# Splitting the second layer's weights on VectorE and ScalarE instead of GpSimd, and a new order of small copies in the layer behind it

## The chip, the cores and the metric

The kernel runs on one core of a Trainium2 chip. The metric is the device time of one execution in microseconds (us). TensorE (PE in the rows) multiplies, VectorE (DVE) and ScalarE (ACT) work element by element and can read TensorE's accumulators, GpSimd (POOL) works element by element on the on-chip memory alone, and SyncE (SP) issues the transfers. Each engine runs its own instructions in order and waits for others by semaphores.

## What is computed

Sliding-window attention over 2 x 768 tokens with 8 heads of 64, then two feed-forward layers over the 1536 tokens, all in float32. The part of the reference that the change touches is the first product of the second layer (`x @ w_in`, 512 to 1024) and what stands around it:

```python
def _moe_ref(x, w_in, w_out):              # first layer: 512 -> 2048 -> 512
    h = np.maximum(x @ w_in, 0.0)
    return (h * h @ w_out).astype(np.float32)

def _moe2_ref(x, w_in, w_out, g_ln):       # second layer: 512 -> 1024 -> 512
    h = x @ w_in
    e = np.exp(h - np.max(h, axis=-1, keepdims=True))
    sm = e / (np.sum(e, axis=-1, keepdims=True) + 1e-09)
    solu = h * sm
    mu = np.mean(solu, axis=-1, keepdims=True)
    var = np.mean((solu - mu) ** 2, axis=-1, keepdims=True)
    ln = (solu - mu) / np.sqrt(var + 1e-06) * g_ln
    return (ln @ w_out).astype(np.float32)
```

## The kernel before

Every float32 product is made of three faster ones. A matrix is split into a high part (a copy rounded to the type fp32r) and a low part (the matrix less its high part, rounded the same way), and TensorE adds high by high, high by low and low by high. So each operand needs one copy for `..._hi` and one subtraction for `..._lo` before a matmul can use it.

**First layer.** The tokens go through in three tiles of 512 (`t` = 0, 1, 2; `LAST1` is 2), and each tile through 16 chunks of 128 of the 2048 hidden columns (`FC1` is 16). On TensorE a chunk is `hidden(t, j)` (12 matmuls, L1245) and `project(t, j)` (12 matmuls, L1260); they are issued as hidden(j+1), project(j), hidden(j+2), project(j+1) and so on. Between hidden(j) and project(j) stand, in `chunk(t, j, u, ahead)`: on ScalarE the relu (L643), the square (L648), the high part of the output weights of this chunk (L650) and the high part of the input weights of the chunk two ahead (L633); on VectorE the high part of the squared activations (L941), their low part (L943), the low part of the output weights (L946) and that of the input weights two ahead (L932). A `project` waits for the `w1_out_ready` of its chunk, which L946 raises. VectorE and ScalarE run through these chunks in order; what other work stands between two chunks in the program runs between them.

**Second layer's input weights.** `w_in` of the second layer is cut into 2 x 2 blocks, and its product with the tokens is made by Strassen's scheme in Winograd's form: seven block products for two tiles of 128 tokens (`PRODUCTS`, `NPROD` is 7, a pair `k` of six). For that the weights need four differences of blocks (`T1` to `T4`, `w2_in_step`) and the split of the seven operands B11, B21, B22, T1, T2, T3, T4 into high and low. Before, GpSimd does all of it during the last tile of the first layer: four subtractions (L543 to L548) and seven times `w2_in_split`, a copy (L535) and a subtraction (L537), each over 128 x 1024 elements. It starts when the fourth chunk of input weights of tile 2 has been split. The first block product waits until all seven are there (`w2_in_ready`); it stands between project 14 and project 15 of the last tile. Later in that tile GpSimd makes the sums of the first layer's result (`y_sum`, L569 to L574), and ScalarE and VectorE split them (`y_high` L678, `y_low` L976).

**Second layer.** For each pair `k` TensorE runs `step(k)`: products 0 to 6 (L1284), and between them, for the pair before, `turn_normed` (8 transposes of a normed tile, L1293) and `contract` (12 matmuls each, L1310, two halves a tile). ScalarE copies four partial results out of the accumulators (`snap`, L720), takes the exponential (`exp_tile`, L725), the square root (`deviation`, L731, behind a load of its function table), the high part of the turned tile (`ln_high`, L737) and the output (`out_copy`, L743). VectorE adds the partial results (`sum_up`, L1020), weighs and counts (`weigh` L1042, `count` L1049, `variance` L1055 to L1060), norms the tile (`norm`, L1066 to L1070) and takes the low part of the turned tile (`ln_low`, L1033, written to `x_lo`). Product 3 of a pair waits for that pair's `snap` 0; `turn_normed(i)` waits for `norm(i)`; each half of `contract(i)` waits for its half of `ln_low(i)`. Tiles are counted 0 to 11; the last pair is `k` = 5. The order of all this is written out by hand in the two loops over `k`, one for ScalarE and one for VectorE.

## Time and profile before

| what | value |
|---|---|
| median of 3 runs | 512.15 us |
| the runs | 512.38, 510.0, 512.15 us |
| the profiled execution | 510.64 us, of which the span of the profile is 508.7 us |
| busy share of the span | PE 95%, DVE 62%, ACT 49%, POOL 29% |
| mean granted clock of TensorE | 0.98 of full speed |

The span is what the profiler shows of one execution; the rest of its time lies around it. A busy PE is not a PE at its peak, since matmuls overlap: one of 512 columns is shown as 0.39 us long while the next one starts 0.227 us later. The granted clock is a share of 2.4 GHz; 0.5 is the lower level of 1.2 GHz.

### The profile page before, as it was taken

How to read it: one execution, taken by the hardware profiler on the slowest of the kernel's cores; microseconds unless marked ns; L12 is line 12 of the kernel's file. 1: busy time of each engine (PE TensorE's matmuls, PEld its weight loads, DVE VectorE, ACT ScalarE, POOL GpSimd, SP SyncE). 2: the span in 40 equal slices, each digit the busy share in tenths (PEclk: the TensorE clock that was granted, in tenths of full speed). 3: DMA queues.
4: the chain of work that ended last, by engine and by line, in shares of the span. 5: the costliest groups of instructions: out<-in, count | busy, mean ns of one | idle time of the engine just before them, and what ended most of it. 6: DMA issues, size and time to landing. Idle time of an engine off the chain costs nothing.

```text
span 508.7 us, 7711 instructions
## 1 busy us (share of the span) xinstructions
PE 482.1 (95%) x2706; PEld 386.3 (76%) x2706; DVE 313.9 (62%) x727; ACT 251.4 (49%) x557; POOL 146.2 (29%) x160
## 2 busy tenths in 40 slices
PE   7799999999999999999997979999989999999787
PEld 4567766888888888888885758888868888888665
DVE  7788883556734534435447996575497585865541
ACT  5899994444344444344354124445265654654511
POOL 4677763059900000000008992063001200000000
PEclk9999999999999999999999889999989999999979
DMA  6655855620000000000000000000000100001001
GB/s 193 230 197 196 287 181 168 228 104 0 0 0 0 1 0 1 0 0 0 1 0 0 1 0 0 0 1 0 0 1 0 43 21 22 21 21 43 14 29 41
DMA packets 12526, 26.02 MB, mean 51 GB/s; under 512 B 3408, under 2 KB 5712, under 8 KB 12368
## 3 DMA queue, kind: packets, MB, share of 16 engines
q1 hardware_dynamic: 12496, 25.64, 14.6%
q8 instruction: 17, 0.28, 0.2%
q14 instruction: 13, 0.11, 0.1%
HBM read 22.48 MB, written 3.15 MB: 50 GB/s over the span
## 4 chain that ended last, share of the span: by engine, by line
PE 80%; DVE 10%; ACT 3%; SPq 3%; issue 2%; DMA 1%; POOL 0%; DVEq 0%; ACTq 0%
PE ps L1245 24%; PE ps L1260 23%; PE ps L1310 13%; PE ps L1284 10%; PE ps L1173 3%; PE ps L1128 2%; DVE w_out_lo L946 2%; PE ps L1137 2%; DVE act_hi L941 2%; PE ps L1293 2%; SPq L369 1%; DVE probs L828 1%; PE ps L1183 1%; DMA w_in_raw<-in_w_in 1%; DVE w_in_lo L932 1%
## 5 line engine op out<-in xcount | busy, mean ns | idle before, releaser
L941 DVE CAST act_hi<-act_sq 128x512 fp32r<-128x512 f32 x48 | 33.9, 706 | 114.8 <-ACT act_sq L648 111.7
L643 ACT ACTIVATE ps<-ps 128x512 f32<-128x512 f32 x48 | 27.9, 582 | 151.3 <-PE ps L1245 151.3
L1260 PE MATMUL ps<-act_hi,w_out_hi 128*128 128x512 f32 x192 | 76.3, 398 | 7.7 <-DVE w_out_lo L946 7.7
L1260 PE MATMUL ps<-act_lo,w_out_hi 128*128 128x512 f32 x192 | 76.1, 396 | 0.0
L1260 PE MATMUL ps<-act_hi,w_out_lo 128*128 128x512 f32 x192 | 75.8, 395 | 0.0
L1245 PE MATMUL ps<-x_hi,w_in_hi 128*128 128x512 f32 x192 | 75.4, 393 | 0.0
L1245 PE MATMUL ps<-x_hi,w_in_lo 128*128 128x512 f32 x192 | 74.8, 390 | 0.0
L1245 PE MATMUL ps<-x_lo,w_in_hi 128*128 128x512 f32 x192 | 74.7, 389 | 0.0
L474 POOL TENSOR_TENSOR probs<-probs,row_inv 128x512 f32<-128x512 f32 (+1 forms) x48 | 45.7, 973 | 21.9 <-DVE row_inv L841 21.9
L587 ACT ACTIVATE probs<-probs,neg_max 128x272 f32<-128x272 f32 (+2 forms) x96 | 46.7, 490 | 6.2 <-DVE neg_max L828 6.2
L1260 PEld LDWEIGHTS ps<-act_hi,w_out_hi 128*128 128x128 f32 x192 | 36.7, 191 | 16.9 <-DVE w_out_lo L946 9.4
L1310 PE MATMUL ps<-w_out_hi,ln_hi 128*128 128x512 f32 x96 | 39.5, 411 | 4.6 <-DVE x_lo L1033 4.6
L946 DVE TENSOR_TENSOR w_out_lo<-w_out_raw,w_out_hi 128x512 fp32r<-128x512 f32 x48 | 43.1, 898 | 0.0
L1245 PEld LDWEIGHTS ps<-x_hi,w_in_hi 128*128 128x128 f32 x192 | 36.2, 188 | 8.7 <-issue 1.3
L1260 PEld LDWEIGHTS ps<-act_hi,w_out_lo 128*128 128x128 f32 x192 | 36.8, 192 | 7.7
L1260 PEld LDWEIGHTS ps<-act_lo,w_out_hi 128*128 128x128 f32 x192 | 36.6, 191 | 7.7
L943 DVE TENSOR_TENSOR act_lo<-act_sq,act_hi 128x512 fp32r<-128x512 f32 x48 | 41.1, 855 | 1.6
L1245 PEld LDWEIGHTS ps<-x_lo,w_in_hi 128*128 128x128 f32 x192 | 36.1, 188 | 7.6
L1245 PEld LDWEIGHTS ps<-x_hi,w_in_lo 128*128 128x128 f32 x192 | 36.2, 188 | 7.4
L932 DVE TENSOR_TENSOR w_in_lo<-w_in_raw,w_in_hi 128x512 fp32r<-128x512 f32 x48 | 38.7, 807 | 2.4 <-ACT w_in_hi L633 2.4
L543 POOL TENSOR_TENSOR t_raw<-w_in_raw 128x1024 f32<-128x1024 f32 x1 | 2.4, 2390 | 128.8 <-DVE w_in_lo L932 128.8
L1310 PE MATMUL ps<-w_out_hi,x_lo 128*128 128x512 f32 x96 | 38.9, 405 | 0.0
(135 smaller groups left out, 906.9 us busy)
## 6 DMA issues: line engine op xcount, KB each, us to landing
w_in_raw<-in_w_in SPq DMA_DIRECT2D x12, 512.0 KB, 3.8
w_out_raw<-in_w_out SPq DMA_DIRECT2D x8, 512.0 KB, 4.6
v_sb<-in_v SPq DMA_DIRECT2D x16, 192.0 KB, 3.5
out<-out_sb SPq DMA_DIRECT2D x12, 256.0 KB, 2.0
k_sb<-in_k_t SPq DMA_DIRECT2D x7, 408.0 KB, 6.3
q_sb<-in_q_t SPq DMA_DIRECT2D x7, 384.0 KB, 5.5
w_out_raw<-in_w_out SPq DMA_DIRECT2D x1, 2048.0 KB, 12.4
v_sinks<-in_v SPq DMA_DIRECT2D x64, 4.0 KB, 2.1
```

The lines of the kernel that those rows point to most:

```text
L474: return pool.tensor_tensor(rows, rows, inv.to_broadcast(list(rows.shape)), ALU.mult)
L587: last = nc.scalar.activation(probs[:, b, u, cols], probs[:, b, u, cols], ACT.Exp, scale=-1.0, bias=neg_max[:, b, u, i:i + 1], accum_out=r ...
L643: nc.scalar.activation(ps[:, H_BANK + u, :], ps[:, H_BANK + u, :], ACT.Relu).then_inc(relu_done, 1)
L932: dve.tensor_tensor(w1_in_lo[:, u, :, :], src, w1_in_hi[:, u, :, :], ALU.subtract).then_inc(w1_in_ready, 1)
L941: dve.tensor_copy(act_hi[:, u, :], act_sq[:, u, :]).then_inc(act_hi_done, 1)
L943: dve.tensor_tensor(act_lo[:, u, :], act_sq[:, u, :], act_hi[:, u, :], ALU.subtract).then_inc(act_lo_done, 1)
L946: dve.tensor_tensor(w1_out_lo[:, u, :], src, w1_out_hi[:, u, :], ALU.subtract).then_inc(w1_out_ready, 1)
L1173: mm(ps[HEAD_DIM * u:HEAD_DIM * (u + 1), X_BANK + col // HALF, col % HALF:col % HALF + size], v_sb[:, b, u, j, :], pt_sb[:, j, width * u + ...
L1245: last = mm(ps[:, H_BANK + u, :], w[:, u, c, :], x[:, c, t * TILE1:(t + 1) * TILE1], start=(c == 0 and m == 0), stop=(c == DC - 1 and m == 2))
L1260: last = mm(ps[:, Y_BANK + c, :], w[:, u, c * P:(c + 1) * P], a[:, u, :], start=(first and m == 0), stop=(final and m == 2), skip_group_ch ...
L1284: last = mm(ps[:, PROD_BANK[n], :], y[:, c, :], w[:, c, :], start=(FRESH[n] and c == 0 and m == 0), stop=(c == 1 and m == 2), skip_group_c ...
L1310: last = mm(ps[:, O_BANK + u, :], a, w[:, f, :], start=(f == 0 and m == 0), stop=(f == FC2 - 1 and m == 2))
```

## The change

GpSimd no longer makes the block differences and the splits of the second layer's input weights. VectorE makes the four differences and the seven low parts, ScalarE the seven high parts, one piece behind each of the chunks 1 to 11 (VectorE) and 2 to 8 (ScalarE) of the last tile, whose loops are written out for that. In the second layer, the square roots of the first two tiles move on ScalarE from the end of pair 0 to behind the first two `snap`s of pair 1; in the last pair `ln_high` of tile 9 moves ahead of the exponential of tile 11, and `ln_high` of tile 10 ahead of the square root of tile 11 and an output copy; on VectorE `weigh` of tile 11 moves ahead of `norm` of tile 10, and `ln_low` of tile 10 ahead of `norm` of tile 11. TensorE's order does not change. For the pairs 1 to 4 the edit of ScalarE's loop gives the order that stood there.

```diff
@@ -36,6 +36,8 @@
 B11, B21, B22, T1, T2, T3, T4 = range(7)
 PRODUCTS = [(A11, B11), (S1, T1), (A12, B21), (S2, T2), (S4, B22), (S3, T3), (A22, T4)]
 NPROD, SNAPS, SUMS = 7, 4, 4
+SPLIT_ORDER = [B11, B21, B22, T1, T2, T3, T4]
+STEP_OF = {T1: 1, T3: 2, T2: 3, T4: 4}
 SCALE = HEAD_DIM**-0.5
 MASKED = -1.0e9
 SUM_EPS = 1e-9
@@ -530,32 +532,6 @@
                                    ALU.subtract).then_inc(w2_ready, 1)
 
 
-            def w2_in_split(n, b):
-
-                pool.tensor_copy(w2_hi_of[b], w2_raw_of[b]).then_inc(w2_in_hi_done, 1)
-                pool.wait_ge(w2_in_hi_done, n + 1)
-                pool.tensor_tensor(w2_lo_of[b], w2_raw_of[b], w2_hi_of[b], ALU.subtract).then_inc(w2_in_ready, 1)
-
-            pool.wait_ge(w2_in_sem, 16 * 4)
-            pool.wait_ge(h_done, FC1 * (TILES1 - 1))
-            pool.wait_ge(w1_in_ready, FC1 * (TILES1 - 1) + 4)
-            b11, b12, b21, b22 = (w2_in_raw[:, n, :, :] for n in range(4))
-            pool.tensor_tensor(w2_raw_of[T1], b12, b11, ALU.subtract).then_inc(w2_in_step, 1)
-            pool.tensor_tensor(w2_raw_of[T3], b22, b12, ALU.subtract).then_inc(w2_in_step, 1)
-            pool.wait_ge(w2_in_step, 1)
-            pool.tensor_tensor(w2_raw_of[T2], b22, w2_raw_of[T1], ALU.subtract).then_inc(w2_in_step, 1)
-            pool.wait_ge(w2_in_step, 3)
-            pool.tensor_tensor(w2_raw_of[T4], b21, w2_raw_of[T2], ALU.subtract).then_inc(w2_in_step, 1)
-            w2_in_split(0, B11)
-            w2_in_split(1, B21)
-            w2_in_split(2, B22)
-            w2_in_split(3, T1)
-            w2_in_split(4, T2)
-            w2_in_split(5, T3)
-            pool.wait_ge(w2_in_step, 4)
-            w2_in_split(6, T4)
-
-
             def y_sum(k):
 
                 raw = [[y_raw[:, 2 * s:2 * s + 2, (2 * k + u) * P:(2 * k + u + 1) * P] for s in range(2)] for u in range(2)]
@@ -688,13 +664,28 @@
                     chunk(t, 0, 0, 2)
                     y_out(t - 1)
                 chunk(t, 1, 1, 3)
-                with act.Fori(1, FC1 // 2 - 1 if t < LAST1 else FC1 // 2 - 3) as jj:
-                    for u in range(2):
-                        chunk(t, 2 * jj + u, u, 2 * jj + u + 2)
                 if t < LAST1:
+                    with act.Fori(1, FC1 // 2 - 1) as jj:
+                        for u in range(2):
+                            chunk(t, 2 * jj + u, u, 2 * jj + u + 2)
                     for u in range(2):
                         chunk(t, FC1 - 2 + u, u, u)
 
+            def w2_in_high(n, b):
+
+                if n == 0:
+                    act.wait_ge(w2_in_sem, 16 * 4)
+                if b in STEP_OF:
+                    act.wait_ge(w2_in_step, STEP_OF[b])
+                nc.scalar.activation(w2_hi_of[b].rearrange("p a b -> p (a b)"), w2_raw_of[b].rearrange("p a b -> p (a b)"),
+                                     ACT.Copy).then_inc(w2_in_hi_done, 1)
+
+            for n in range(NPROD):
+                chunk(LAST1, 2 + n, n % 2, 4 + n)
+                if n == 4:
+                    act.wait_ge(w1_in_ready, FC1 * LAST1 + 4)
+                w2_in_high(n, SPLIT_ORDER[n])
+            chunk(LAST1, 9, 1, 11)
             chunk(LAST1, FC1 - 6, 0, FC1 - 4)
             act.wait_ge(y_out_dve, 2)
             act.wait_ge(y_out_act, 2)
@@ -746,6 +737,9 @@
                 last = k == PAIRS2 - 1
                 snap(k, 0)
                 snap(k, 1)
+                if k == 1:
+                    deviation(0)
+                    deviation(1)
                 if k > 0 and not last:
                     act.wait_ge(prod_done, NPROD * k)
                     act.wait_ge(y_out_dve, 2 * ((k + 1) // 2 + 1))
@@ -759,21 +753,21 @@
                     ln_high(2 * k - 2)
                 exp_tile(2 * k)
                 snap(k, 3)
+                if last:
+                    ln_high(2 * k - 1)
                 exp_tile(2 * k + 1)
                 if k == 0:
                     y_out(TILES1 - 1)
-                if last:
+                if k > 0:
+                    if not last:
+                        ln_high(2 * k - 1)
                     deviation(2 * k)
-                if k > 0:
-                    ln_high(2 * k - 1)
-                if not last:
-                    deviation(2 * k)
-                    deviation(2 * k + 1)
-                if k > 0:
+                    if not last:
+                        deviation(2 * k + 1)
                     out_copy(2 * k - 2)
+            ln_high(TILES2 - 2)
             deviation(TILES2 - 1)
             out_copy(TILES2 - 3)
-            ln_high(TILES2 - 2)
             ln_high(TILES2 - 1)
             out_copy(TILES2 - 2)
             out_copy(TILES2 - 1)
@@ -986,16 +980,49 @@
                     chunk(t, 0, 0, 2)
                     y_out(t - 1)
                 chunk(t, 1, 1, 3)
-                with dve.Fori(1, FC1 // 2 - 1 if t < LAST1 else FC1 // 2 - 3) as jj:
-                    for u in range(2):
-                        chunk(t, 2 * jj + u, u, 2 * jj + u + 2)
                 if t < LAST1:
+                    with dve.Fori(1, FC1 // 2 - 1) as jj:
+                        for u in range(2):
+                            chunk(t, 2 * jj + u, u, 2 * jj + u + 2)
                     for u in range(2):
                         chunk(t, FC1 - 2 + u, u, u)
 
+            def w2_in_sum(b, left, right):
+
+                dve.tensor_tensor(w2_raw_of[b], left, right, ALU.subtract).then_inc(w2_in_step, 1)
+
+            def w2_in_low(n, b):
+
+                dve.wait_ge(w2_in_hi_done, n + 1)
+                dve.tensor_tensor(w2_lo_of[b], w2_raw_of[b], w2_hi_of[b], ALU.subtract).then_inc(w2_in_ready, 1)
+
+            b11, b12, b21, b22 = (w2_in_raw[:, n, :, :] for n in range(4))
+            dve.wait_ge(w2_in_sem, 16 * 4)
+            dve.wait_ge(h_done, FC1 * LAST1)
+            w2_in_sum(T1, b12, b11)
+            chunk(LAST1, 2, 0, 4)
+            w2_in_sum(T3, b22, b12)
+            chunk(LAST1, 3, 1, 5)
+            dve.wait_ge(w2_in_step, 1)
+            w2_in_sum(T2, b22, w2_raw_of[T1])
+            chunk(LAST1, 4, 0, 6)
+            dve.wait_ge(w2_in_step, 3)
+            w2_in_sum(T4, b21, w2_raw_of[T2])
+            chunk(LAST1, 5, 1, 7)
+            w2_in_low(0, SPLIT_ORDER[0])
+            chunk(LAST1, 6, 0, 8)
+            w2_in_low(1, SPLIT_ORDER[1])
+            chunk(LAST1, 7, 1, 9)
+            w2_in_low(2, SPLIT_ORDER[2])
+            chunk(LAST1, 8, 0, 10)
+            w2_in_low(3, SPLIT_ORDER[3])
+            chunk(LAST1, 9, 1, 11)
+            w2_in_low(4, SPLIT_ORDER[4])
             chunk(LAST1, FC1 - 6, 0, FC1 - 4)
+            w2_in_low(5, SPLIT_ORDER[5])
             y_low(0, 0)
             chunk(LAST1, FC1 - 5, 1, FC1 - 3)
+            w2_in_low(6, SPLIT_ORDER[6])
             y_low(0, 1)
             chunk(LAST1, FC1 - 4, 0, FC1 - 2)
             y_low(0, 2)
@@ -1091,16 +1118,17 @@
                 variance(2 * k)
                 if last:
                     ln_low(2 * k - 1)
+                weigh(2 * k + 1)
+                if last:
                     norm(2 * k)
-                weigh(2 * k + 1)
                 if 0 < k and not last:
                     ln_low(2 * k - 1)
                 count(2 * k + 1)
                 variance(2 * k + 1)
                 if k == 0:
                     y_out(TILES1 - 1)
+            ln_low(TILES2 - 2)
             norm(TILES2 - 1)
-            ln_low(TILES2 - 2)
             ln_low(TILES2 - 1)
 
         @block.tensor
```

Three places show the new order. The first is VectorE in chunks 10 and 11 of the last tile, before the change. L941, L943, L946 and L932 are the four instructions of a chunk (a high part, then three low parts), L976 the low parts of the first layer's result; what a row waits for stands in brackets.

```order
L941 CAST act_hi_100<-act_sq_99 128x512 [waits sq_done]
L943 TENSOR_TENSOR act_lo_101<-act_sq_99,act_hi_100 128x512 [waits act_hi_done]
L946 TENSOR_TENSOR w1_out_lo_98<-w1_out_raw_50,w1_out_hi_97 128x512 [waits w1_out_hi_done]
L932 TENSOR_TENSOR w1_in_lo_54<-w1_in_raw_49,w1_in_hi_53 128x512 [waits w1_in_hi_done]
L976 TENSOR_TENSOR y_lo_even_119<-y_raw_108,y_hi_even_118 128x512 [waits y_hi_done]
L941 CAST act_hi_100<-act_sq_99 128x512 [waits sq_done]
L943 TENSOR_TENSOR act_lo_101<-act_sq_99,act_hi_100 128x512 [waits act_hi_done]
L946 TENSOR_TENSOR w1_out_lo_98<-w1_out_raw_50,w1_out_hi_97 128x512 [waits w1_out_hi_done]
L932 TENSOR_TENSOR w1_in_lo_54<-w1_in_raw_49,w1_in_hi_53 128x512 [waits w1_in_hi_done]
L976 TENSOR_TENSOR y_lo_even_119<-y_raw_108,y_hi_even_118 128x256 [waits y_hi_done]
```

The same stretch with the change, from the CAST of chunk 10 to the `y_low` behind chunk 11; L997 is the new low part of a block of the second layer's weights, L935 to L926 the chunk, L970 `y_low`.

```order
L935 CAST act_hi_100<-act_sq_99 128x512 [waits sq_done]
L937 TENSOR_TENSOR act_lo_101<-act_sq_99,act_hi_100 128x512 [waits act_hi_done]
L940 TENSOR_TENSOR w1_out_lo_98<-w1_out_raw_50,w1_out_hi_97 128x512 [waits w1_out_hi_done]
L926 TENSOR_TENSOR w1_in_lo_54<-w1_in_raw_49,w1_in_hi_53 128x512 [waits w1_in_hi_done]
L997 TENSOR_TENSOR w2_in_lo_104<-w2_in_raw_106,w2_in_hi_102 128x1024 [waits w2_in_hi_done]
L970 TENSOR_TENSOR y_lo_even_119<-y_raw_108,y_hi_even_118 128x512 [waits y_hi_done]
L935 CAST act_hi_100<-act_sq_99 128x512 [waits sq_done]
L937 TENSOR_TENSOR act_lo_101<-act_sq_99,act_hi_100 128x512 [waits act_hi_done]
L940 TENSOR_TENSOR w1_out_lo_98<-w1_out_raw_50,w1_out_hi_97 128x512 [waits w1_out_hi_done]
L926 TENSOR_TENSOR w1_in_lo_54<-w1_in_raw_49,w1_in_hi_53 128x512 [waits w1_in_hi_done]
L997 TENSOR_TENSOR t4_lo_114<-t4_raw_113,t4_hi_117 128x1024 [waits w2_in_hi_done]
L970 TENSOR_TENSOR y_lo_even_119<-y_raw_108,y_hi_even_118 128x256 [waits y_hi_done]
```

Behind either chunk one subtraction over 128 x 1024 elements has come in ahead of `y_low`; behind the chunks before these two it stands alone between two chunks.

The second place is ScalarE where pair 0 ends and pair 1 begins, before the change. The `std` rows are the square roots of tiles 0 and 1, the `snaps` rows behind them the first two partial results of pair 1.

```order
L725 ACTIVATE expo,ff_sum<-neg_h,ff_negmax 128x1024 [waits ff_max_done]
L683 ACTIVATE y_raw<-ps 128x512 [waits y_done] x2
L731 ACT_TABLE_LOAD
L731 ACTIVATE std<-var_b 128x1 [waits var_ready] x2
L720 ACTIVATE snaps<-ps 128x512 [waits prod_done] x2
L678 ACTIVATE y_hi_even<-y_raw 128x512 [waits y_out_act,y_out_dve,prod_done]
L678 ACTIVATE y_hi_even<-y_raw 128x256
L678 ACTIVATE y_hi_even<-y_sums 128x1024 [waits y_summed]
L720 ACTIVATE snaps<-ps 128x512 [waits prod_done]
```

With the change, from the same row on:

```order
L716 ACTIVATE expo,ff_sum<-neg_h,ff_negmax 128x1024 [waits ff_max_done]
L659 ACTIVATE y_raw<-ps 128x512 [waits y_done] x2
L711 ACTIVATE snaps<-ps 128x512 [waits prod_done] x2
L722 ACT_TABLE_LOAD
L722 ACTIVATE std<-var_b 128x1 [waits var_ready] x2
L654 ACTIVATE y_hi_even<-y_raw 128x512 [waits y_out_act,y_out_dve,prod_done]
L654 ACTIVATE y_hi_even<-y_raw 128x256
L654 ACTIVATE y_hi_even<-y_sums 128x1024 [waits y_summed]
L711 ACTIVATE snaps<-ps 128x512 [waits prod_done]
```

The two `snaps` have moved ahead of the table load and the square roots; nothing else in the stretch has moved.

The third place is the last pair. On ScalarE before the change, from the exponential of tile 10 to the square root of tile 11 (`ln_hi` x2 is `ln_high` of tile 9):

```order
L725 ACTIVATE expo,ff_sum<-neg_h,ff_negmax 128x1024 [waits ff_max_done]
L720 ACTIVATE snaps<-ps 128x512 [waits prod_done]
L725 ACTIVATE expo,ff_sum<-neg_h,ff_negmax 128x1024 [waits ff_max_done]
L731 ACT_TABLE_LOAD
L731 ACTIVATE std<-var_b 128x1 [waits var_ready]
L737 ACTIVATE ln_hi<-ps 128x512 [waits ln_turned] x2
L743 ACTIVATE out_sb<-ps 128x512 [waits out_stored_even,out_done]
L731 ACTIVATE std<-var_b 128x1 [waits var_ready]
```

With the change, from the same row on; the second `ln_hi` x2 is `ln_high` of tile 10:

```order
L716 ACTIVATE expo,ff_sum<-neg_h,ff_negmax 128x1024 [waits ff_max_done]
L711 ACTIVATE snaps<-ps 128x512 [waits prod_done]
L728 ACTIVATE ln_hi<-ps 128x512 [waits ln_turned] x2
L716 ACTIVATE expo,ff_sum<-neg_h,ff_negmax 128x1024 [waits ff_max_done]
L722 ACT_TABLE_LOAD
L722 ACTIVATE std<-var_b 128x1 [waits var_ready]
L734 ACTIVATE out_sb<-ps 128x512 [waits out_stored_even,out_done]
L728 ACTIVATE ln_hi<-ps 128x512 [waits ln_turned] x2
L722 ACTIVATE std<-var_b 128x1 [waits var_ready]
```

`ln_high` of tile 9 has moved ahead of the second exponential and of the table load, that of tile 10 ahead of the square root of tile 11. On VectorE in the same pair, before the change (`x_lo` x2 is `ln_low` of tile 9, `normed` is `norm` of tile 10, `expo` is `weigh` of tile 11):

```order
L1060 TENSOR_SCALAR var_b<-var_a,ff_inv 128x1 [waits stats]
L1033 TENSOR_TENSOR x_lo<-ps,ln_hi 128x512 [waits ln_hi_done] x2
L1066 RECIPROCAL rstd<-std 128x1 [waits std_ready]
L1068 TENSOR_TENSOR row_gain<-rstd,ff_inv 128x1 [waits rstd_done]
L1070 TENSOR_SCALAR normed<-expo,mean_var,row_gain 128x1024 [waits rstd_done]
L1042 TENSOR_TENSOR expo<-neg_h,expo 128x1024 [waits ff_exp_done]
L1043 TENSOR_SCALAR ff_den<-ff_sum 128x1
```

and with it:

```order
L1087 TENSOR_SCALAR var_b<-var_a,ff_inv 128x1 [waits stats]
L1060 TENSOR_TENSOR x_lo<-ps,ln_hi 128x512 [waits ln_hi_done] x2
L1069 TENSOR_TENSOR expo<-neg_h,expo 128x1024 [waits ff_exp_done]
L1070 TENSOR_SCALAR ff_den<-ff_sum 128x1
L1093 RECIPROCAL rstd<-std 128x1 [waits std_ready]
L1095 TENSOR_TENSOR row_gain<-rstd,ff_inv 128x1 [waits rstd_done]
L1097 TENSOR_SCALAR normed<-expo,mean_var,row_gain 128x1024 [waits rstd_done]
```

`weigh` of tile 11 has moved ahead of `norm` of tile 10.

## Rows read from the trace of the kernel before

**Rows 1.** Waits of PE: who for whom; us in total, times, longest us.

```profile
PE ps L1260 <- DVE w_out_lo L946: 7.7, 4, 3.6
PE ps L1310 <- DVE x_lo L1033: 4.6, 2, 2.7
PE ps L1284 <- ACT snaps L720: 2.5, 1, 2.5
```

**Rows 2.** Chain that ended last, in order of time: start us, us, what.

```profile
313.16 2.72 PE ps L1245 x12
315.88 2.72 PE ps L1260 x12
...
486.25 0.87 PE ps L1293 x8
```

**Rows 3.** Windows of PE: stretch, its length, PE busy (instructions), granted clock, DMA share, GB/s.

```profile
268.39:307.72 39.33, 31.63 (x121) 0.91 0.00 0
...
478.82:505.30 26.48, 21.91 (x89) 0.87 0.08 30
```

**Rows 4.** Timeline of POOL: start us, us, engine, line, operation, output<-input, shapes.

```profile
276.84 2.68 POOL L548 TENSOR_TENSOR t_raw<-w_in_raw,t_raw 128x1024 f32<-128x1024 f32 x1
```

**Rows 5.** Timeline of DVE in the last tile; in brackets idle before, and releaser.

```profile
277.23 2.83 DVE L946 TENSOR_TENSOR w_out_lo<-w_out_raw,w_out_hi 128x512 fp32r<-128x512 f32 x1
...
317.31 0.43 DVE L941 CAST act_hi<-act_sq 128x512 fp32r<-128x512 f32 x1 [3.08 <-ACT act_sq L648]
...
318.38 0.68 DVE L946 TENSOR_TENSOR w_out_lo<-w_out_raw,w_out_hi 128x512 fp32r<-128x512 f32 x1
...
330.31 1.23 DVE L976 TENSOR_TENSOR y_lo_even<-y_raw,y_hi_even 128x512 fp32r<-128x512 f32 x1
```

**Rows 6.** Groups by line and shape: busy us, mean ns; idle before.

```profile
L976 DVE TENSOR_TENSOR y_lo_odd<-y_sums,y_hi_odd 128x1024 fp32r<-128x1024 f32 x3 | 3.7, 1219 | 0.0
...
L678 ACT ACTIVATE y_hi_odd<-y_sums 128x1024 fp32r<-128x1024 f32 x3 | 3.2, 1063 | 0.0
...
L537 POOL TENSOR_TENSOR w_in_lo<-w_in_raw,w_in_hi 128x1024 fp32r<-128x1024 f32 x4 | 10.8, 2712 | 0.3
```

**Rows 7.** Windows of all engines: length, busy (x) of PE, PEld, DVE, ACT, POOL; clock.

```profile
268.00:308.00 40.00, 32.30 (x124) 25.08 (x123) 36.63 (x20) 11.09 (x20) 37.88 (x18) 0.91 0.00 0
...
380.00:462.00 82.00, 82.00 (x395) 68.59 (x394) 59.96 (x149) 45.96 (x78) 5.74 (x8) 1.00 0.06 20
```

**Rows 8.** Timelines of ACT, PE and DVE where pair 1 begins.

```profile
372.42 1.28 ACT L731 ACT_TABLE_LOAD   x1
...
374.90 1.07 ACT L720 ACTIVATE snaps<-ps 128x512 f32<-128x512 f32 x2
...
375.54 0.50 PE L1284 MATMUL ps<-t_hi,y_hi_odd 128*128 128x512 f32 x1 [2.54 <-ACT snaps L720]
...
383.61 0.39 PE L1310 MATMUL ps<-w_out_hi,ln_hi 128*128 128x512 f32 x1
...
376.25 0.81 DVE L1070 TENSOR_SCALAR normed<-expo,mean_var,row_gain 128x1024 f32<-128x1024 f32 x1
...
381.71 1.28 DVE L1033 TENSOR_TENSOR x_lo<-ps,ln_hi 128x512 fp32r<-128x512 f32 x2
```

**Rows 9.** Timelines of ACT, DVE and PE in the last pair.

```profile
477.63 1.15 ACT L725 ACTIVATE expo<-neg_h,ff_negmax 128x1024 f32<-128x1024 f32 x1 [4.02 <-DVE ff_negmax L1027]
...
478.00 0.21 DVE L1060 TENSOR_SCALAR var_b<-var_a,ff_inv 128x1 f32<-128x1 f32 x1
...
480.90 1.29 DVE L1033 TENSOR_TENSOR x_lo<-ps,ln_hi 128x512 fp32r<-128x512 f32 x2 [2.69 <-ACT ln_hi L737]
...
483.22 1.22 DVE L1042 TENSOR_TENSOR expo<-neg_h,expo 128x1024 f32<-128x1024 f32 x1
...
475.21 1.03 PE L1293 MATMUL ps<-identity,normed 128*128 128x128 f32 x8
...
481.65 0.50 PE L1310 MATMUL ps<-w_out_hi,ln_hi 128*128 128x512 f32 x1 [2.67 <-DVE x_lo L1033]
```

## The prediction

> **What bounds the kernel now.** I read the waits first. TensorE is 95% busy, so only the places where it stands still, and what they do to its clock, can give time back. Three waits are long enough to matter: `project` for the low part of its weights, 7.7 us in four waits; `contract` for VectorE's low part, 4.6 us in two; a block product for ScalarE's `snaps`, 2.5 us [rows 1]. All three lie where the change works. Then the chain: in the undisturbed first layer a call of 12 matmuls takes 2.72 us and `hidden` follows `project` without a gap, so a chunk costs 5.44 us and a matmul 0.227 us [rows 2]. Then the windows, for what a stretch takes beside what its matmuls need at that price [rows 3].
>
> **Stretch A, the last tile's chunks beside GpSimd.** From 268.39 to 307.72 TensorE does five chunks (121 matmuls are counted, one of them on the edge) in 39.33 us [rows 3]. At the undisturbed price they need 5 x 5.44 = 27.2 us. So 12.1 us are lost, 7.7 of them in the waits and about 4.4 in the lower clock: the stretch has a granted clock of 0.91, which is a mix of 2.4 and 1.2 GHz, and what came before the fall was TensorE standing idle. The cause is in the timelines: GpSimd's subtraction runs from 276.84 for 2.68 us [rows 4]; VectorE's low part of the weights, begun at 277.23, takes 2.83 us, and the same instruction takes 0.68 us at 318.38, when GpSimd is silent [rows 5]. VectorE is held by GpSimd inside its instructions, and `project` waits for VectorE.
>
> **The change there.** GpSimd's 18 instructions (37.88 us of busy time in the stage [rows 7]) go. VectorE gets eleven subtractions over 128 x 1024. The same shape of `y_low` takes 1.22 us [rows 6]. ScalarE gets seven copies of that size at 1.06 us [rows 6]; 7.4 us in a stage where it is busy 11.09 of 40 us [rows 7]. One piece stands behind a chunk, so it falls into VectorE's idle time ahead of the next CAST, 3.08 us [rows 5], and costs nothing if it fits. If it overran, there is a second cover: L946 ends at 319.06 [rows 5], while `project` of that chunk starts at 315.88 + 2 x 2.72 = 321.32 [rows 2], 2.26 us later. So a piece may last 3.08 + 2.26 = 5.3 us before TensorE waits. Prices that the rows hold for a piece run from 1.22 to 2.83 us, the dearest one beside GpSimd [rows 5, 6]. All are below 5.3, so I take nothing.
>
> The tight place is chunks 10 and 11, where GpSimd's `y_sum` runs (eight instructions) and `y_low` stands behind the new piece. There a 128 x 512 `y_low` took 1.23 us where 0.68 is the price alone, 0.55 more [rows 5]. From the CAST of chunk 10 VectorE must do two chunks (0.43 + 3 x 0.68 = 2.47 us each), two pieces (2.44), two `y_low` (0.68 and about 0.4) and three instructions of chunk 12 (1.8): 10.3 us, and eight waits of 0.55 make 14.7. `project` 12 is due 2 x 5.44 + (321.32 - 317.31) = 14.9 us after that CAST. It fits by 0.2; the bounds are nothing and about 1 us, and I take nothing, since eight waits is already the most that GpSimd's eight instructions can make. Stretch A gives 12.1 us, at least 11.
>
> Here a page speaks against the change. The Trainium skill (Perfetto Trace Analysis, Optimizing Scalar/DVE Operations) says that work may be offloaded to GPSIMD when VectorE is saturated, and adds that the two share a read port of the on-chip memory, so that it might not help. By its first half this change is the wrong way round; the time by that is the second rival below. The trace bears out the second half: 2.83 us against 0.68.
>
> **Stretch B, pair 1 begins.** Product 3 waits 2.54 us for a snap that ScalarE starts at 374.90, behind a table load that starts at 372.42 [rows 8]. In the new order the snap stands where that load stood: it starts at 372.42, and product 3 can start 0.64 us later (375.54 - 374.90), at 373.06, where TensorE is nearly ready. But TensorE then runs into VectorE, whose queue is not changed: `norm` of tile 0 ends at 376.25 + 0.81 = 377.06, and `ln_low` of tile 0 starts at 381.71; neither row has idle time ahead of it, so nothing of this moves [rows 8]. Products 3 and 4 end at 373.06 + 2.72 = 375.78; the transposes wait 1.3 us for the norm, take 0.87 [rows 2], products 5 and 6 end at 380.65, and `contract` waits for `ln_low`: 381.71 + 0.75 = 382.46, the 0.75 being the way from the start of `ln_low` at 480.90 to that of `contract` at 481.65 [rows 9]. Before, that `contract` started at 383.61 [rows 8]. So 1.15 us of the 2.5 us wait and its low clock comes back; the rest turns into two shorter waits. Whether these lower the clock is open. Waits of 1.9 us and more did (4.6 less 2.7 for the shorter of the two of `contract` [rows 1]); a call of 12 at the lower clock took 486.25 - 481.65 = 4.6 us in place of 2.72 [rows 2, 9]. If the last wait of 1.8 us does it too, the stretch loses 0.7 instead. I take the gain of 1.15, since each new wait is shorter than any that the clock fell behind in a row here. From pair 2 to the end of the steady part TensorE has no idle time at clock 1.00 [rows 7] and ScalarE's chain moves up with VectorE's, so the gain is kept.
>
> **Stretch C, the last pair.** From 478.82, the end of the last `contract` that runs without a wait, to 505.30 TensorE needs 72 matmuls and two sets of transposes: 72 x 0.227 + 2 x 0.87 = 18.1 us; it takes 26.48 [rows 2, 3]. So 8.4 us are lost in the two waits of 4.6 us [rows 1] and in low clock after each. The first: `ln_low` of tile 9 waits 2.69 us for `ln_high` [rows 9], which ScalarE does behind exponential, table load and square root, though its transposes were begun at 475.21. In the new order `ln_high` runs from about 475.9 to 477.0; the exponential still starts at 477.63, because it waited 4.02 us for VectorE [rows 9]. `ln_low` follows the variance, which ends at 478.21, and `contract` of tile 9 can start at 478.2 + 0.75 = 478.95, 0.1 late. VectorE then does the weighing: 478.2 + 1.25 + 1.2 = 480.6 [rows 9]; then `norm` of tile 10 in 1.1 to 1.2 (483.22 - 480.90 less `ln_low`): 481.8. The transposes of tile 10 are due at 478.95 + 2.72 = 481.67, so 0.2 late. The square root is no later than before: 477.63 + 1.25 + 1.28 + 0.2 = 480.4 [rows 8, 9]. Behind it: count and variance end at about 483.8 (2 us, as for tile 10's), `ln_low` of tile 10 is then usable at 484.6 where `contract` is due at 485.4; `norm` of tile 11 ends at 486.3 where its transposes are due at 488.2. 0.35 us of new waits stay. Stretch C gives 8.0 us; the low bound, one wait of some 1.2 us and one fall of the clock (1.9), is 4.9.
>
> **Sum.** The profiled execution took 510.64 us: 510.64 - 12.1 - 1.15 - 8.0 = 489.4. The median of the runs is 1.5 us above that execution, so the same sum gives 490.9 from it. I take the middle, 490.1.
>
> **The rivals.**
> - *The tail gives part only.* The transposes of tile 10 or a `contract` wait long enough for the clock to fall once. For it: VectorE has `weigh`, `norm`, `count` and `ln_low` in one queue with 0.2 us to spare in one place. Against it: the slacks above. 490.1 + 3.1 = 493.2.
> - *VectorE becomes the bound in stretch A.* It is busy 36.63 of 40 us [rows 7]; eleven pieces of 1.22 make 50 us, 10 more instead of 12.1 less: 512.2, no change. Against it: the busy time holds GpSimd's share. The stage's 20 instructions at their prices alone are 5 x 2.47 = 12.4 us. That is the page's first half; this trace speaks against it.
> - *Small losses in A and B.* A chunk around `y_sum` late by 1 us and the clock lower in stretch B (1.8): 492.9.
> - *Slower.* VectorE's low part of a piece waits for ScalarE's high part, and the next chunk is queued behind it. The high part stands three chunks ahead, 16.3 us. If it came later than that plus the cover of 5.3 us, each of the seven pieces would hold TensorE, and from 3.4 us a piece on the kernel is slower by over 2.6 us: 514 and more. ScalarE's idle time speaks against it.
>
> **How the numbers follow.** Forecast 0.78, its own range 488.0 to 492.2 (the spread of the runs shown, 510.0 to 512.38, and the bounds of B); part of the tail 0.10; small losses 0.07; VectorE as the bound 0.03; slower 0.02. About 0.5%, 2.6 us, is what a measurement can tell from no change. Faster: 0.95; the same: 0.03; slower: 0.02. The range takes in the first three cases: 487.5 to 494.2.
>
> **What the profile after would show.** Right: no wait of L940's `project` for VectorE and clock 1.00 through the last tile; VectorE's subtractions over 128 x 1024 at 1.2 us; in pair 1 short waits of TensorE for the norm and for `ln_low` in place of the one for `snaps`; no wait over 0.5 us behind 470 us of the old count. Wrong: a chunk over 5.44 us in chunks 2 to 12, or a wait of `contract` near 2 us in the last pair.

## The result and the profile after

| | before | with the change |
|---|---|---|
| median | 511.58 us (4 runs, 510.0 to 512.38) | 489.81 us (4 runs, 489.16 to 492.54) |
| the profiled execution, its span | 510.64 us, 508.7 us | 489.26 us, 487.4 us |
| granted clock, mean of the span | 0.98 | 1.00 |

The ratio (new time over old) is 0.9588, 95% interval 0.9543 to 0.9634. The forecast was 490.1 us.

The busy line of the changed kernel's profile page, and the first of its waits of TensorE (who for whom; us in total, times, longest us), which answer to [rows 1]:

```profile
PE 474.0 (97%) x2706; PEld 381.4 (78%) x2706; DVE 302.0 (62%) x738; ACT 258.2 (53%) x564; POOL 111.0 (23%) x142
...
PE ps L1345 <- DVE w_in_hi L778: 1.4, 1, 1.4
PE ps L1338 <- DVE x_lo L1060: 1.4, 1, 1.4
PE ps L1321 <- DVE normed L1097: 1.3, 1, 1.3
```

`project` (now L1288) no longer waits for VectorE, and no product (L1312) for `snaps`. Two waits of about 1.3 us stand where pair 1 begins; L1345 is at the start of the kernel. VectorE's busy share has not moved, though it has the eleven pieces as well.

The windows answer to [rows 3, 7] (all engines: length, busy and count of PE, PEld, DVE, ACT, POOL, then the clock):

```profile
268.00:308.00 40.00, 40.00 (x178) 33.14 (x177) 26.15 (x39) 22.20 (x35) 0.00 (x0) 1.00 0.00 0
...
476.00:480.00 4.00, 4.00 (x20) 3.29 (x19) 1.29 (x2) 1.29 (x3) 0.00 (x0) 1.00 0.00 0
```

In stretch A TensorE does 178 matmuls where it did 124, at clock 1.00. VectorE does 39 instructions instead of 20 in 26.15 instead of 36.63 us. The last pair now runs at 1.00, and the profile shows no wait of TensorE in it. VectorE's low part of tile 9 and ScalarE's high part ahead of it, where [rows 9] had an idle time of 2.69 us:

```profile
462.59 1.09 ACT L728 ACTIVATE ln_hi<-ps 128x512 fp32r<-128x512 f32 x2 [2.21 <-PE ps L1321]
...
464.90 1.28 DVE L1060 TENSOR_TENSOR x_lo<-ps,ln_hi 128x512 fp32r<-128x512 f32 x2
```

To size each term apart from the rest of an execution I use three marks that every version has: the CAST on VectorE just before stretch A, the first block product on TensorE, and the last copy of the output on ScalarE. First their rows in the timelines of the kernel before, then in those of the changed kernel (start us, us, engine, line, operation; in brackets idle time and its end):

```profile
266.95 0.43 DVE L941 CAST act_hi<-act_sq 128x512 fp32r<-128x512 f32 x1 [1.88 <-ACT act_sq L648]
356.51 0.39 PE L1284 MATMUL ps<-w_in_hi,y_hi_even 128*128 128x512 f32 x1
505.50 0.60 ACT L743 ACTIVATE out_sb<-ps 128x512 f32<-128x512 f32 x1 [4.84 <-PE ps L1310]
```

```profile
266.87 0.43 DVE L935 CAST act_hi<-act_sq 128x512 fp32r<-128x512 f32 x1 [1.88 <-ACT act_sq L624]
344.31 0.39 PE L1312 MATMUL ps<-w_in_hi,y_hi_even 128*128 128x512 f32 x1
370.23 0.50 PE L1338 MATMUL ps<-w_out_hi,ln_hi 128*128 128x512 f32 x1 [1.39 <-DVE x_lo L1060]
484.21 0.60 ACT L734 ACTIVATE out_sb<-ps 128x512 f32<-128x512 f32 x1 [4.84 <-PE ps L1338]
```

From the CAST to the first product: 356.51 - 266.95 = 89.56 us before and 77.44 now, so stretch A gave 12.12. From the first product to the first `contract` (383.61 in [rows 8]): 27.10 before and 25.92 now, so B gave 1.18. From the first product to the last copy: 148.99 before and 139.90 now; 9.09 less B leaves 7.91 for C. The terms were 12.1, 1.15 and 8.0.

### The profile page after: what moved, and what is told of

The parts are those of the page before. It is cut to its first block, busy times and chain, and to the rows that moved or that the text cites. A ratio compares the mean times of both kernels' runs of the same rounds, so it can differ in the third digit from the quotient of the medians.

```text
span 487.4 us, 7630 instructions
## 1 busy us (share of the span) xinstructions
PE 474.0 (97%) x2706; PEld 381.4 (78%) x2706; DVE 302.0 (62%) x738; ACT 258.2 (53%) x564; POOL 111.0 (23%) x142
## 4 chain that ended last, share of the span: by engine, by line
PE 87%; DVE 7%; ACT 3%; DMA 1%; issue 1%; POOL 1%; SPq 0%; DVEq 0%
PE ps L1273 27%; PE ps L1288 26%; PE ps L1338 14%; PE ps L1312 9%; PE ps L1201 3%; PE ps L1156 3%; DVE probs L822 2%; PE ps L1321 2%; PE ps L1165 2%; PE ps L1211 1%; ACT probs L563 1%; DMA k_sb<-in_k_t 1%; POOL probs L476 1%; DVE neg_h L1047 1%; DVE x_lo L847 1%
## 5 line engine op out<-in xcount | busy, mean ns | idle before, releaser
L935 DVE CAST act_hi<-act_sq 128x512 fp32r<-128x512 f32 x48 | 23.5, 490 | 114.7 <-ACT act_sq L624 111.6
L1288 PE MATMUL ps<-act_hi,w_out_hi 128*128 128x512 f32 x192 | 74.7, 389 | 0.0
L1288 PE MATMUL ps<-act_hi,w_out_lo 128*128 128x512 f32 x192 | 74.7, 389 | 0.0
L1288 PE MATMUL ps<-act_lo,w_out_hi 128*128 128x512 f32 x192 | 74.7, 389 | 0.0
L545 POOL TENSOR_TENSOR y_sums<-y_raw 128x256 f32<-128x256 f32 x6 | 5.1, 856 | 226.2 <-DVE w_out_lo L940 177.2
L1288 PEld LDWEIGHTS ps<-act_hi,w_out_lo 128*128 128x128 f32 x192 | 36.0, 188 | 7.6
L1288 PEld LDWEIGHTS ps<-act_lo,w_out_hi 128*128 128x128 f32 x192 | 36.1, 188 | 7.5
L1288 PEld LDWEIGHTS ps<-act_hi,w_out_hi 128*128 128x128 f32 x192 | 36.0, 188 | 7.4
L1338 PE MATMUL ps<-w_out_hi,ln_hi 128*128 128x512 f32 x96 | 38.3, 399 | 1.4 <-DVE x_lo L1060 1.4
L1338 PE MATMUL ps<-w_out_hi,x_lo 128*128 128x512 f32 x96 | 37.5, 391 | 0.0
L937 DVE TENSOR_TENSOR act_lo<-act_sq,act_hi 128x512 fp32r<-128x512 f32 x48 | 36.5, 760 | 1.7
L1338 PE MATMUL ps<-w_out_lo,ln_hi 128*128 128x512 f32 x96 | 37.4, 389 | 0.0
L926 DVE TENSOR_TENSOR w_in_lo<-w_in_raw,w_in_hi 128x512 fp32r<-128x512 f32 x48 | 35.9, 750 | 1.7 <-ACT w_in_hi L609 1.7
## 6 DMA issues: line engine op xcount, KB each, us to landing
w_out_raw<-in_w_out SPq DMA_DIRECT2D x1, 2048.0 KB, 12.1
```

Of the source, the lines that this page charges most:

```text
L926: dve.tensor_tensor(w1_in_lo[:, u, :, :], src, w1_in_hi[:, u, :, :], ALU.subtract).then_inc(w1_in_ready, 1)
L935: dve.tensor_copy(act_hi[:, u, :], act_sq[:, u, :]).then_inc(act_hi_done, 1)
L937: dve.tensor_tensor(act_lo[:, u, :], act_sq[:, u, :], act_hi[:, u, :], ALU.subtract).then_inc(act_lo_done, 1)
L1288: last = mm(ps[:, Y_BANK + c, :], w[:, u, c * P:(c + 1) * P], a[:, u, :], start=(first and m == 0), stop=(final and m == 2), skip_group_ch ...
L1338: last = mm(ps[:, O_BANK + u, :], a, w[:, f, :], start=(f == 0 and m == 0), stop=(f == FC2 - 1 and m == 2))
```

## The experiments

The same marks in each profiled execution (us). The runs are four or five for each kernel, but two each for e6 and e7. e1 to e4 shared a chip, e5 to e7 another, e8 and e9 a third, so medians compare best within one of these groups.

| kernel | CAST to first product | first product to last copy | median of its runs |
|---|---|---|---|
| before | 89.56 | 148.99 | 511.58 |
| changed | 77.44 | 139.90 | 489.81 |
| e1 split alone | 77.44 | 146.10 | 497.66 |
| e2 order alone | 89.57 | 139.87 | 501.15 |
| e3 roots back | 77.43 | 140.93 | 489.75 |
| e4 copies moved | 77.43 | 138.97 | 488.41 |
| e5 side work | 98.26 | 139.92 | 509.79 |
| e6 side writes | 77.43 | 140.20 | 489.82 |
| e7 three more a piece | 91.29 | 139.87 | 504.1 |
| e8 changed, again | 77.43 | 139.89 | 489.82 |
| e9 copies moved, again | 77.44 | 138.96 | 490.05 |

**The two halves (e1, e2).** The new split with the old order of the second layer, and the other way round. For e1 the parts in the second layer are undone (ScalarE's shown; VectorE's `ln_low`, `norm` and `weigh` likewise):

```diff
-                if k == 1:
-                    deviation(0)
-                    deviation(1)
...
-                if last:
-                    ln_high(2 * k - 1)
...
-            ln_high(TILES2 - 2)
             deviation(TILES2 - 1)
             out_copy(TILES2 - 3)
+            ln_high(TILES2 - 2)
```

For e2 GpSimd gets `w2_in_split` and the differences back, and the loops of `chunk` are the old ones (its diff is the first layer's part of the change, read backwards).

> The changed kernel with the order of the copies in the second layer put back: only the split has moved from GpSimd. If stretch A holds the 12.1 us that the windows gave it, the time is 510.64 - 12.1 = 498.5 us for an execution like the profiled one, with no wait of project for VectorE, and the three waits of the second layer as before (2.5, 2.7 and 1.9 us) with low clock behind each. Rival, the stretches are not independent (the second layer takes up what the first gives): over 503 us.

> The kernel before with only the second layer's order changed; GpSimd still splits. If stretches B and C hold 1.15 + 8.0 us: 501.5 us, the four waits of project of 7.7 us as before. Rival, the tail's gain came from the moved split in part: over 505 us.

Measured: e1 497.66 us (ratio 0.9752, 0.9718 to 0.9785), e2 501.15 us (0.9827, 0.9791 to 0.9864). The kernel before took 510.52 us on that chip, so undoing the order leaves a gain of 12.9 and undoing the split one of 9.4; together 22.2, and the whole change gave 21.8 (511.58 - 489.81). The halves add up, as the table shows more sharply: the split alone has the changed kernel's first column, the order alone its second, and e2's first column is that of before. Only e1's second column differs from that of before, which is taken up below. Waits of e1, then of e2:

```profile
PE ps L1334 <- DVE x_lo L1057: 4.8, 3, 2.7
PE ps L1308 <- ACT snaps L711: 2.5, 1, 2.5
```

```profile
PE ps L1264 <- DVE w_out_lo L949: 8.0, 4, 3.6
PE ps L1314 <- DVE x_lo L1036: 1.4, 1, 1.4
PE ps L1297 <- DVE normed L1073: 1.2, 1, 1.2
```

e1's profiled execution (495.55 us) is the fastest of its four, the others took 497.4 to 498.02. Its second column is 2.9 us under that of before, with nearly the same waits [rows 1]. The windows behind the wait of 2.54 us for `snaps` and behind the one of 1.90 us in the last pair show why, first of the kernel before, then of e1 (columns as above):

```profile
374.00:378.00 4.00, 2.46 (x7) 1.99 (x8) 3.75 (x13) 3.06 (x7) 0.00 (x0) 0.78 0.00 0
378.00:382.00 4.00, 4.00 (x19) 3.28 (x18) 3.97 (x10) 1.85 (x4) 0.97 (x2) 0.79 0.02 4
...
492.00:496.00 4.00, 4.00 (x12) 3.13 (x12) 0.32 (x1) 0.00 (x0) 0.00 (x0) 0.57 0.07 24
```

```profile
362.00:366.00 4.00, 2.58 (x11) 2.12 (x12) 3.79 (x13) 3.32 (x7) 0.00 (x0) 1.00 0.00 0
366.00:370.00 4.00, 4.00 (x23) 3.12 (x21) 3.96 (x10) 2.79 (x5) 1.08 (x2) 1.00 0.01 4
...
480.00:484.00 4.00, 4.00 (x24) 3.39 (x23) 1.29 (x2) 1.09 (x2) 0.00 (x0) 1.00 0.00 0
```

TensorE stood still equally long, and in e1 the clock stayed at 2.4 GHz. So a wait of 1.9 to 2.5 us is followed by the lower clock in one execution and not in another. Which of the moves in the last pair bring its gain, those on ScalarE or those on VectorE, was not tried apart.

**The roots of pair 0 (e3).** They go back to the end of pair 0:

```diff
-                if k == 1:
-                    deviation(0)
-                    deviation(1)
...
                     y_out(TILES1 - 1)
+                    deviation(0)
+                    deviation(1)
```

> The changed kernel with the square roots of tiles 0 and 1 back at the end of pair 0, all else as changed. Theory (VectorE's queue sets the start of the first contract, so that the moved roots are worth only 1.15 us): 490.4 us beside 489.3 for the changed kernel's profiled execution, with one wait of 2.5 us for snaps and low clock behind it, and no wait for ln_low. Rival (the whole wait and its low clock were worth 4.4 us): 493.7.

Measured 489.75 us (0.959, 0.9556 to 0.9623). The wait for `snaps` is back (2.5 us), those for the norm and `ln_low` are gone, and the second column is 1.03 us longer. The medians (489.75; 489.81 and 489.82 for the changed kernel, which was not run beside it) show nothing of it. e1 says when the move is worth anything: there too the roots are in the old place, but the clock stays up, and from the first product (344.40) to the first `contract` it is 25.92 us, the same as with the move. The window behind the wait in e3, and that `contract` in e1:

```profile
362.00:366.00 4.00, 2.84 (x7) 2.27 (x8) 3.82 (x11) 2.94 (x6) 0.00 (x0) 0.66 0.00 0
```

```profile
370.32 0.50 PE L1334 MATMUL ps<-w_out_hi,ln_hi 128*128 128x512 f32 x1 [0.20 <-DVE x_lo L1057]
```

In e1 TensorE still waits 0.20 us for VectorE's `ln_low`, which sets that time; where the clock falls (0.66 in e3) TensorE comes later than `ln_low`.

**The next limit there (e4, and with the changed kernel on one chip e8, e9).** The two last copies of the first layer's result leave VectorE's queue ahead of `norm` and go to ScalarE, behind the `snap`s of pair 1:

```diff
+                if k == 1:
+                    for c in range(2, DC):
+                        act.wait_ge(y_done, DC * LAST1 + c + 1)
+                        nc.scalar.activation(y_raw[:, c, LAST1 * TILE1:(LAST1 + 1) * TILE1], ps[:, Y_BANK + c, :],
+                                             ACT.Copy).then_inc(y_out_dve, 1)
...
-                if k == 0:
-                    y_out(TILES1 - 1)
```

> The changed kernel with the two copies of the first layer's last result that VectorE makes ahead of the norm of tile 0 given to ScalarE, behind the third snap of pair 1. Theory (VectorE's queue is the bound in stretch B): norm of tile 0 and ln_low move up by 1.2 us, the wait for the norm falls from 1.3 to about 0.1 us, the first contract and all behind it come 1.2 us earlier: 488.1 us for an execution like the profiled one. Rival (ScalarE, now busier, becomes the bound): the same time or slower, 489 to 491.

> The changed kernel once more, beside the version with the two moved copies on one chip. Theory: each of the two waits of TensorE where pair 1 begins (1.25 us for the norm, 1.39 us for the low part of ln) costs its own length and no more, so this kernel stays at about 489.8 us (0.958 of the kernel before) and shows both waits. Rival: the version with the moved copies was only on a better chip, and the two agree within 0.5 us here.

> The version with the two last copies of the first layer's result moved from VectorE to ScalarE, on the same chip as the changed kernel. Theory: without the wait for the norm it is 1.0 us faster, as its span was (486.4 beside 487.4 us): about 488.7 us where the changed kernel has 489.8. Rival: no difference, within 0.5 us.

e4 measured 488.41 us, but the changed kernel was not run beside it. (e3 was: 489.75 us, 1.3 more, where its second column is 2.0 us longer than e4's.) Side by side in five rounds, e8 took 489.82 us (0.9576, 0.955 to 0.9602) and e9 490.05 (0.9577, 0.9554 to 0.9599): no difference that five runs can show (e8's went from 488.44 to 491.44 us), so the gain in time that I expected is not shown. In the traces it is there: the wait for the norm is down to 0.3 us, and the stretch behind the first product is 0.93 us shorter in both profiled executions. But executions differ by more than that ahead of it: e8's profiled one spent 2.2 us more before the CAST (269.05 beside 266.87) and had the same lengths after it. The windows of the first 60 us, of the changed kernel and then of e8:

```profile
0.00:60.00 60.00, 54.55 (x606) 37.68 (x608) 48.50 (x226) 49.94 (x172) 40.09 (x68) 1.00 0.64 214
```

```profile
0.00:60.00 60.00, 52.55 (x576) 35.87 (x576) 46.55 (x215) 47.44 (x164) 37.95 (x66) 0.97 0.62 209
```

The attention at the start did 30 matmuls fewer by then, at a lower clock; in e8 TensorE waits there up to 2.3 us for VectorE's `neg_max`, in the other execution 0.7. Of the changed kernel these two executions show the spread to lie there; why it waits longer stays open, and of the slowest execution (492.54 us) there is no trace.

**Is it GpSimd's work, or the late weights? (e5, e6).** Both kernels keep the changed split and let GpSimd do work beside it whose results nothing reads: e5 its old 18 instructions (11 subtractions, 7 copies of 128 x 1024), e6 40 fills of that size, which write only. Both start where the old work did (269.16 and 269.82 us; 269.48 in the kernel before) and last about as long. The loops of the two edits, one behind the other:

```diff
+            for n in range(18):
+                if n:
+                    pool.wait_ge(side, n)
+                if n < 4 or n % 2 == 1:
+                    pool.tensor_tensor(spare, left, right, ALU.subtract).then_inc(side, 1)
+                else:
+                    pool.tensor_copy(spare, left).then_inc(side, 1)
...
+            for n in range(40):
+                if n:
+                    pool.wait_ge(side, n)
+                pool.memset(spare, 0.0).then_inc(side, 1)
```

> The changed kernel, and GpSimd runs the 18 instructions that it ran before in the same stretch (eleven subtractions, seven copies, 128 x 1024), on a spare place that nobody reads. Theory (VectorE is held inside its instructions by GpSimd's): VectorE's subtractions over 128 x 512 take about 2.8 us again, with five instructions a chunk instead of four about 10 us a chunk over 40 us: 12 to 19 us lost, 501 to 508 us. Rival (what cost time was that GpSimd delivered late, not that it worked): 489.4 us, VectorE at 0.68 us.

> The changed kernel, and GpSimd fills a spare place with zeros 40 times over 128 x 1024 in the same stretch, some 0.95 us each: work that reads nothing. If VectorE is held by whatever GpSimd does, its subtractions take 1.1 to 1.6 us in place of 0.68 and a chunk may overrun. If it is held only by what GpSimd reads, as the Trainium skill (SBUF - State Buffer, Who interferes with whom) has it for instructions with two inputs, they stay at 0.68 us and only the CAST, one input, may be longer; time 489.4 us.

e5 took 509.79 us (0.9979, 0.9921 to 1.0037), e6 489.82 (0.9564, 0.9531 to 0.9597). VectorE's timeline in e5, with GpSimd at work and after its last instruction, and one row of GpSimd:

```profile
275.44 2.84 DVE L954 TENSOR_TENSOR w_out_lo<-w_out_raw,w_out_hi 128x512 fp32r<-128x512 f32 x1
...
291.13 3.39 DVE L1006 TENSOR_TENSOR t_raw<-w_in_raw,t_raw 128x1024 f32<-128x1024 f32 x1
...
314.18 0.68 DVE L954 TENSOR_TENSOR w_out_lo<-w_out_raw,w_out_hi 128x512 fp32r<-128x512 f32 x1
...
308.23 2.68 POOL L545 TENSOR_TENSOR w_out_raw<-w_out_hi 128x1024 f32<-128x1024 f32 x1
```

TensorE's wait in e5:

```profile
PE ps L1302 <- DVE w_out_lo L954: 14.1, 4, 5.6
```

In e6, beside the fills (last row):

```profile
278.23 1.23 DVE L945 CAST act_hi<-act_sq 128x512 fp32r<-128x512 f32 x1 [1.95 <-ACT act_sq L634]
...
280.10 0.68 DVE L950 TENSOR_TENSOR w_out_lo<-w_out_raw,w_out_hi 128x512 fp32r<-128x512 f32 x1
...
281.30 1.22 DVE L1002 TENSOR_TENSOR t_raw<-w_in_raw,t_raw 128x1024 f32<-128x1024 f32 x1
283.67 1.01 DVE L945 CAST act_hi<-act_sq 128x512 fp32r<-128x512 f32 x1 [1.15 <-ACT act_sq L634]
...
289.11 0.79 DVE L945 CAST act_hi<-act_sq 128x512 fp32r<-128x512 f32 x1 [1.36 <-ACT act_sq L634]
...
269.82 41.78 POOL L543 MEMSET w_out_raw<- 128x1024 f32 x40 [130.32 <-DVE w_in_lo L936]
```

Work that nobody waits for costs 98.26 - 77.44 = 20.8 us, all in the stretch beside it, and `project` waits for VectorE again (14.1 us in four waits, the longest 5.6). So GpSimd's instructions hold VectorE's, and the rival, that only the weights' place in the order mattered, falls. The loss is more than the 12.1 of the kernel before: VectorE now has the pieces too (up to 3.39 us each beside GpSimd), and from 272.11 to 316.6 us it has no idle time. Not every work of GpSimd does this: beside the fills of e6 the subtractions keep their 0.68 and 1.22 us. The fills read nothing, which points to GpSimd's reading; they are also shorter (41.78 / 40 = 1.04 us), and the two were not tried apart. The Trainium skill (SBUF — State Buffer, Who interferes with whom) states it so: an instruction of VectorE with two inputs in the on-chip memory contends with one of GpSimd that reads it, not with one that only writes. Both runs agree.

**How long may a piece be? (e7).** Three more subtractions of 128 x 1024 stand behind each of the first nine pieces; their results go to free accumulators and are not read. The loop of the edit, without two waits on VectorE that go with it (VectorE has no idle time at either):

```diff
+                for _ in range(3):
+                    wait(dve, side, len(spent))
+                    spent.append(1)
+                    dve.tensor_tensor(ps[:, U_BANK:U_BANK + 2, :], w2_out_hi[:, 0:2, :].bitcast(F32),
+                                      w2_out_hi[:, 2:4, :].bitcast(F32), ALU.subtract).then_inc(side, 1)
```

> The changed kernel with three more subtractions over 128 x 1024 behind each of the first nine pieces on VectorE (result into accumulators that are free), so that a piece lasts some 4.9 us. The prediction's cover of 5.3 us for each piece says no loss: 489.4 us. Rival: the 2.26 us behind L940 are there once and not for each chunk, so a row of pieces is limited by the idle 3.08 us alone; each chunk then takes 2.4 + 4.9 = 7.3 us in place of 5.44, and 9 x 1.9 - 2.3 = 14 us and some low clock are lost: 503 to 508 us.

It took 504.1 us (0.9843, 0.981 to 0.9875). A chunk with its piece in VectorE's timeline, and TensorE's waits, with the first of them and the one behind the ninth piece:

```profile
282.16 0.42 DVE L936 CAST act_hi<-act_sq 128x512 fp32r<-128x512 f32 x1
...
284.43 1.22 DVE L1003 TENSOR_TENSOR t_raw<-w_in_raw,t_raw 128x1024 f32<-128x1024 f32 x1
285.56 3.77 DVE L998 TENSOR_TENSOR ps<-w_out_hi 128x1024 f32<-128x1024 f32 x3
289.24 0.42 DVE L936 CAST act_hi<-act_sq 128x512 fp32r<-128x512 f32 x1
```

```profile
PE ps L1304 <- DVE w_out_lo L941: 11.0, 9, 1.3
...
283.96 0.50 PE L1304 MATMUL ps<-act_hi,w_out_hi 128*128 128x512 f32 x1 [0.92 <-DVE w_out_lo L941]
...
333.47 0.50 PE L1304 MATMUL ps<-act_hi,w_out_hi 128*128 128x512 f32 x1 [1.30 <-DVE w_out_lo L941]
...
268.00:308.00 40.00, 35.12 (x151) 27.77 (x150) 39.45 (x46) 20.02 (x32) 0.00 (x0) 1.00 0.00 1
```

A piece of 4.8 us (289.24 - 284.43) is under the 5.3 us that the prediction allowed. TensorE does not wait behind the first piece, but behind each of the other eight (0.92, then 1.30 to 1.34 us), and once more, 0.81 us, beside `y_sum`. The rival that was put down beside the expectation holds, but for the low clock: the window from 268 to 308 us (last row) has 1.00, and so has the stretch from 308 to 340 us.

## Why the prediction was right, and where it was not

- **Stretch A, 12.1 us: right in size and cause.** VectorE was held inside its instructions by GpSimd, as e5 shows; with GpSimd silent its prices are those of [rows 5, 6], and the stretch runs at 5.44 us a chunk.
- **"A piece may last 5.3 us": this step failed, without harm.** The 2.26 us between VectorE's low part and `project` is a reserve that is there once. VectorE's idle time of 3.08 us is there in each chunk, so in a long row of pieces each may last 3.08 us, and longer ones lose the rest. In e7 a chunk with its piece takes 7.08 us (289.24 - 282.16) in place of 5.44; nine times the 1.64 that are too much, less the reserve of 2.26, make 12.5. Measured to the `project` behind the ninth piece it is 12.5 too: 333.47 - 268.00 (the CAST of chunk 1) is 65.47, where nine chunks of 5.44 and the 4.0 from a CAST to its `project` make 52.96. The other 1.3 of the 13.85 in the table came behind that, where `y_sum` runs and the reserve was used up. The real pieces took 1.22 us (1.76 beside `y_sum`) and fit the 3.08 alone. The same error is in the working of the rival "slower".
- **Chunks 10 and 11, 14.7 of 14.9 us: no `project` waited, and the sum was too large.** From the CAST of chunk 10 (315.83) the low part for chunk 12 ended 13.7 us later (329.57). In VectorE's timeline, beside `y_sum` and after it:

```profile
318.11 1.76 DVE L997 TENSOR_TENSOR w_in_lo<-w_in_raw,w_in_hi 128x1024 fp32r<-128x1024 f32 x1
319.80 1.22 DVE L970 TENSOR_TENSOR y_lo_even<-y_raw,y_hi_even 128x512 fp32r<-128x512 f32 x1
...
322.97 1.22 DVE L940 TENSOR_TENSOR w_out_lo<-w_out_raw,w_out_hi 128x512 fp32r<-128x512 f32 x1
...
328.88 0.69 DVE L940 TENSOR_TENSOR w_out_lo<-w_out_raw,w_out_hi 128x512 fp32r<-128x512 f32 x1
```

The 0.55 us that GpSimd adds to an instruction was right (1.76 for 1.22, 1.22 for 0.68). I had summed durations, though, and here the next instruction starts up to 0.08 us before the shown end of the one ahead (318.11 + 1.76 = 319.87 against 319.80), and not all eight waits came in full.
- **Stretch B, 1.15 us: right in size (1.18), and in the waits that take the place of the old one** (1.25 us for the norm; 1.39 where 1.8 was worked out). The clock stayed at 1.00 behind both, which the prediction had left open. But the term is one of an execution in which the clock falls behind the old wait; where it does not, as in e1, the move of the roots is worth nothing. The prediction's "waits of 1.9 us and more did" lower the clock was read from one execution, and is no rule.
- **Stretch C, 8.0 us: right (7.91).** `ln_high` of tile 9 is ahead of the exponential and `ln_low` runs without an idle time ahead of it; the wait that [rows 9] show ahead of `contract` is gone, and so is the other one of [rows 1]. But this size, too, is that of an execution in which the clock fell behind both waits. In e1, whose clock fell once less in this stretch, the same order is worth less: 146.10 - 139.90 = 6.2.
- **The rivals.** VectorE did not become the bound: its busy time before held GpSimd's share. The tail gave all; small losses did not come; ScalarE's high parts were in time, since no `project` waited.
- **The sum.** The profiled execution took 489.26 us where 489.4 was worked out for it, and the medians of 489.81 and 489.82 are 0.3 from the forecast. With runs from 489.16 to 492.54 us, so close a hit of the total is in part luck; the three stretches, each measured between its own marks, are the firmer ground.

## What to carry to other kernels

Before an engine is called full, price its instructions where its neighbour is silent: here 20 instructions showed 36.63 us of busy time and come to 12.4 at their undisturbed prices, so the kernel became faster by moving work onto VectorE. Cover that comes once (a buffer's lead) and cover that comes with every step (idle time in each) must not be added when a cost repeats. A gain of 1 us in one stretch is measured between two marks of the trace, since executions differ by more than that elsewhere.

## What was not expected of the hardware

A CAST from float32 to fp32r on VectorE, one input and one output, took 0.43 to 1.23 us beside GpSimd's fills where it takes 0.43 alone, while subtractions with two inputs kept their time. In three chunks in a row it took 1.23, 1.01 and 0.79 us, 0.22 less each time. A chunk of 5.44 us is five fills (41.78 / 40 = 1.044 us each) and 0.22 more, so it looks as if the CAST waits for the end of the fill under way. The same section of the Trainium skill says that a cast can enter a mode that takes both port pairs, and so contend with GpSimd; e6 agrees in that the CAST is held, and does not show the mode. And the same wait of TensorE, 1.90 or 2.54 us long, was followed by the lower clock in one execution and by the full one in another; what decides it stays open.
